# Score products of one attention unit from 128-row contractions, and a head's keys split in one operation

### What does this kernel compute?

```python
# attention: q, k, v of (4 batches, 8 heads, 576 rows, 64)
scores = scale * np.matmul(q, k.transpose(0, 1, 3, 2))
kth = np.partition(scores, -32, axis=-1)[..., -32:-31]
scores = np.where(scores >= kth, scores, -1000000000.0)
scores = scores - np.max(scores, axis=-1, keepdims=True)
attn = np.exp(scores)
attn = attn / (np.sum(attn, axis=-1, keepdims=True) + 1e-09)
x = np.matmul(attn, v)                     # then laid out as 2304 tokens x 512
# first layer: w_in 512 x 2048, w_out 2048 x 512
h = x @ w_in
y = (h - np.tanh(h)) @ w_out
# second layer, the same shapes
h = y @ w2_in
out = np.where(h > 0.0, h, np.exp(np.minimum(h, 0.0)) - 1.0) @ w2_out
```

### Which lines change?

The keys are laid out otherwise. Both halves of the partitions are now loaded with all 576 keys of a head. ScalarE writes the high part of rows 64 to 127 into a buffer (`under`, one of it) whose rows 0 to 63 hold zeros; GpSimd subtracts that buffer from the loaded keys, so that the result has the high parts in rows 0 to 63 and the rests in rows 64 to 127. The queries, which stand twice in the partitions, are split as before. A score unit is now four matmuls of 128 rows: `q_hi` and `q_lo` against either half of the keys (so rest with rest is also added). A head's splits come at most one in a slot, ScalarE makes its splits of q and k after the tanh and the copy of the transposed weights, and the x tiles are copied out of PSUM straight into the ring that holds `xT_lo`.

```diff
--- before.py
+++ after.py
@@ -126,6 +126,7 @@
     QRING = 3
     RAW = 4
     SCORES = 5
+    KEPT = 1
     qgroups = []
     q_of = {}
     for u in units:
@@ -156,8 +157,11 @@
             k_load_slot.setdefault(last_use[b - 1, h] - 1, []).append((b, h))
     k_order = sorted(first_use, key=lambda bh: (first_use[bh], bh))
     k_split_slot = {}
-    for n, bh in enumerate(k_order):
-        k_split_slot.setdefault(first_use[bh] - 3, []).append(n)
+    slot = T
+    for n, (b, h) in reversed(list(enumerate(k_order))):
+        freed = last_use[b - 1, h] + 1 if b > 0 else -1
+        slot = max(min(first_use[b, h] - 3, slot - 1), freed)
+        k_split_slot.setdefault(slot, []).insert(0, n)
     q_blanks = [n for n, group in enumerate(qgroups) if group[0].tail]
     k_split_of = {bh: n for n, bh in enumerate(k_order)}
     v_load_slot = {}
@@ -197,6 +201,7 @@
 
         xt_at = at[0]
         xt_hi = place("xT_hi", [P, KC, RING * P], F32R)
+        xt_raw = place("xT_raw", [P, KC, RING * P], offset=at[0])
         xt_lo = place("xT_lo", [P, KC, RING * P], F32R)
         xt_end = at[0]
         y_turned = place("yT_of_tiles", [P, KC, RING * P], offset=xt_at)
@@ -213,14 +218,14 @@
 
 
         attention_at = at[0]
-        keys_hi, keys_lo, keys_raw = place_split("kT_halves", [P, H, HALF])
+        keys_raw = place("kT_raw", [P, H, S], offset=at[0])
+        keys = place("kT_high_low", [P, H, S], F32R)
+        under = place("zeros_over_kT_high", [P, KEPT, S], F32R)
         vals = place("v_rows", [P, FULL + 1, PAIRS, 2 * D])
         q_hi, q_lo, q_raw = place_split("qT_twice", [P, QRING, 2 * P])
         sc = place("scores", [P, SCORES, S])
         wk = place("work", [P, 2, S])
         pt = place("weights_T", [P, 2, FULL + 1, P])
-        tail_raw = place("tail_xT", [P, KC, P])
-        tile_raw = place("tile_xT", [P, KC, P])
         attention_end = at[0]
 
 
@@ -253,6 +258,7 @@
         w_in = [sem(f"w_in{i}") for i in range(2 * FB)]
         blank_set, ident_set, floor_set, zeros_set, power_set = (
             sem("blank_set"), sem("ident_set"), sem("floor_set"), sem("zeros_set"), sem("power_set"))
+        under_set = sem("under_set")
         w_high, w_split = sem("w_high"), sem("w_split")
         scored, copied, folded, bounded = sem("scored"), sem("copied"), sem("folded"), sem("bounded")
         chain, chain_late = sem("chain"), sem("chain_late")
@@ -367,8 +373,7 @@
                 if b > 0:
                     sp.wait_ge(scored, last_use[b - 1, h] + 1)
                 for half in (0, 1):
-                    sp.dma_start(keys_raw[half * D:half * D + D, h, :], kT[b][:, h, half * HALF:(half + 1) * HALF]
-                                 ).then_inc(k_in[h], DMA)
+                    sp.dma_start(keys_raw[half * D:half * D + D, h, :], kT[b][:, h, :]).then_inc(k_in[h], DMA)
 
             def load_v(b, j):
                 if b > 0:
@@ -481,19 +486,25 @@
                 if u.t < RAW:
                     pe.wait_ge(q_in[n % QRING], 2 * DMA)
                     pe.wait_ge(k_in[u.head], 2 * DMA)
-                    products = ((q_raw, keys_raw),)
-                else:
-                    pe.wait_ge(q_split, n - Q_RAW + 1)
-                    pe.wait_ge(k_split, k_split_of[u.batch, 2 * u.pair + 1 if u.tail else u.head] + 1)
-                    products = ((q_hi, keys_hi), (q_hi, keys_lo), (q_lo, keys_hi))
-                after(pe, copied, u.t)
-                after(pe, folded, 2 * u.t)
-                parts = ((0, 2 * u.pair), (1, 2 * u.pair + 1)) if u.tail else ((place_, u.head),)
-                terms = [(e, h, l, r) for e, h in parts for l, r in products]
-                for i, (e, h, l, r) in enumerate(terms):
+                    after(pe, copied, u.t)
+                    after(pe, folded, 2 * u.t)
                     for half in (0, 1):
                         rows = slice(half * D, half * D + D)
-                        mm = pe.matmul(ps[:, half, 0:HALF], l[rows, n % QRING, e * P:(e + 1) * P], r[rows, h, :],
+                        mm = pe.matmul(ps[:, half, 0:HALF], q_raw[rows, n % QRING, place_ * P:(place_ + 1) * P],
+                                       keys_raw[rows, u.head, half * HALF:(half + 1) * HALF], start=True, stop=True)
+                    mm.then_inc(scored, 1)
+                    return
+                last = k_split_of[u.batch, 2 * u.pair + 1 if u.tail else u.head]
+                pe.wait_ge(q_split, n - Q_RAW + 1)
+                pe.wait_ge(k_split, last + 1)
+                pe.wait_ge(copied, u.t)
+                pe.wait_ge(folded, 2 * u.t)
+                parts = ((0, 2 * u.pair), (1, 2 * u.pair + 1)) if u.tail else ((place_, u.head),)
+                terms = [(e, h, q) for e, h in parts for q in (q_hi, q_lo)]
+                for half in (0, 1):
+                    for i, (e, h, q) in enumerate(terms):
+                        mm = pe.matmul(ps[:, half, 0:HALF], q[:, n % QRING, e * P:(e + 1) * P],
+                                       keys[:, h, half * HALF:(half + 1) * HALF],
                                        start=(i == 0), stop=(i == len(terms) - 1))
                 mm.then_inc(scored, 1)
 
@@ -646,7 +657,8 @@
             def k_high_part(n):
                 b, h = k_order[n]
                 sc_e.wait_ge(k_in[h], (b + 1) * 2 * DMA)
-                high(keys_hi[:, h, :], keys_raw[:, h, :]).then_inc(k_high, 1)
+                after(sc_e, k_split, n - KEPT + 1)
+                high(under[D:P, n % KEPT, :], keys_raw[D:P, h, :]).then_inc(k_high, 1)
 
             def copy_scores(u):
                 sc_e.wait_ge(scored, u.t + 1)
@@ -675,22 +687,20 @@
             def copy_x(u):
                 e = event_of[u.t]
                 sc_e.wait_ge(attended, e + 1)
+                tile = R + u.batch // 2 if u.tail else u.tile
+                cols = x_columns(tile)
+                if u.pair == 0 and seq_of[tile] >= RING:
+                    sc_e.wait_ge(h_done, (seq_of[tile] - RING) // GN * FC + FC)
                 if u.tail:
-                    half = u.batch % 2
-                    if u.pair == 0 and half == 0 and u.batch > 0:
-                        sc_e.wait_ge(x_split, seq_of[R + u.batch // 2 - 1] + 1)
-                    to = tail_raw[:, u.pair, half * D:(half + 1) * D]
-                    high(to, ps[:, B_OUT, 0:D]).then_inc(x_out, 1)
+                    at_col = cols.start + u.batch % 2 * D
+                    high(xt_raw[:, u.pair, at_col:at_col + D], ps[:, B_OUT, 0:D]).then_inc(x_out, 1)
                 else:
-                    if u.pair == 0 and u.tile > 0:
-                        sc_e.wait_ge(x_split, seq_of[u.tile - 1] + 1)
-                    high(tile_raw[:, u.pair, :], ps[:, B_OUT, 0:P]).then_inc(x_out, 1)
+                    high(xt_raw[:, u.pair, cols], ps[:, B_OUT, 0:P]).then_inc(x_out, 1)
 
             def x_high_part(tile):
                 sc_e.wait_ge(x_out, event_of[last_unit_of[tile]] + 1)
                 after(sc_e, y_saved[seq_of[tile] % RING], seq_of[tile] // RING * DMA)
-                raw = tail_raw if tile >= R else tile_raw
-                high(xt_hi[:, :, x_columns(tile)], raw[:, :, :]).then_inc(x_high, 1)
+                high(xt_hi[:, :, x_columns(tile)], xt_raw[:, :, x_columns(tile)]).then_inc(x_high, 1)
 
             def tanh_step(i):
                 sc_e.wait_ge(h_done, i + 1)
@@ -744,14 +754,14 @@
                 if y_in.get(s - 1, 0) % FC == FC - 1:
                     for j in range(GN):
                         copy_y(y_in[s - 1] // FC, j)
+                if s in h_in:
+                    tanh_step(h_in[s])
+                if exped_u:
+                    copy_turned(exped_u)
                 if s in q_split_slot:
                     q_high_part(q_split_slot[s])
                 for n in k_split_slot.get(s, ()):
                     k_high_part(n)
-                if s in h_in:
-                    tanh_step(h_in[s])
-                if exped_u:
-                    copy_turned(exped_u)
                 for n in w_slot.get(s, ()):
                     w_high_part(n)
                 if at_last(s - 1) in Y_AT:
@@ -866,6 +876,7 @@
 
             nc.vector.memset(best[:, :, 0:1], 0.0).then_inc(floor_set, 1)
             nc.vector.memset(vals[0:P - REST, FULL, :, :], 0.0).then_inc(zeros_set, 1)
+            nc.vector.memset(under[0:D, :, :].bitcast(F32), 0.0).then_inc(under_set, 1)
             for s in range(-1, LAST + 1):
                 new, old, exped_u = unit(s), unit(s - 1), unit(s - 2)
                 if new:
@@ -937,8 +948,8 @@
             def x_low_part(tile):
                 po.wait_ge(x_high, seq_of[tile] + 1)
                 cols = x_columns(tile)
-                raw = tail_raw if tile >= R else tile_raw
-                nc.gpsimd.tensor_tensor(xt_lo[:, :, cols], raw[:, :, :], xt_hi[:, :, cols], ALU.subtract).then_inc(x_split, 1)
+                nc.gpsimd.tensor_tensor(xt_lo[:, :, cols], xt_raw[:, :, cols], xt_hi[:, :, cols], ALU.subtract
```

(6 more changed lines are left out.)

### Where does the old version spend its time?

How to read it: one execution, slowest core, us unless ns; L and a number is a source line. 1 busy time by engine, 2 the same in 40 slices (tenths; PEclk the granted TensorE clock), 3 DMA queues, 4 the chain that set the end, 5 groups by cost and what they waited for, 6 DMA issues and landing times.

```text
span 1182.0 us, 24639 instructions
## 1 busy us (share of the span) xinstructions
PE 1134.0 (96%) x8552; PEld 995.0 (84%) x8552; DVE 807.9 (68%) x2255; ACT 727.5 (62%) x1741; POOL 596.0 (50%) x941
## 2 busy tenths in 40 slices
PE   4678999999999999999999999999999999999997
PEld 2556999999999999999999999988888888888886
DVE  7999999999999999999999992546422222223121
ACT  4888889788888888888888874444322222222221
POOL 3898668676668667677666662022222222222221
PEclk9757999999999999999999999999999999999999
DMA  5430022001121010121100102530020020010000
GB/s 154 144 121 15 11 60 68 20 15 32 26 74 43 15 33 11 34 64 50 33 15 15 32 2 90 179 125 1 1 72 1 1 72 1 1 54 1 1 37 18
DMA packets 53034, 51.39 MB, mean 43 GB/s; under 512 B 9136, under 2 KB 40368, under 8 KB 52912
## 3 DMA queue, kind: packets, MB, share of 16 engines
q1 hardware_dynamic: 52912, 49.83, 14.4%
HBM read 40.37 MB, written 9.44 MB: 42 GB/s over the span
## 4 chain that ended last, share of the span: by engine, by line
PE 92%; DVE 3%; issue 2%; POOL 2%; ACT 0%; DMA 0%; SPq 0%; POOLq 0%; DVEq 0%
PE ps L543 20%; PE ps L561 17%; PE ps L578 17%; PE ps L599 17%; PE ps L522 8%; PE ps L496 7%; PE ps L507 5%; DVE best L833 1%; PE ps L508 1%; DVE work L841 1%; POOL w_out_lo L935 1%; DVE work L813 1%; POOL scores L973 0%; POOL w_in_lo L935 0%; ACT scores L654 0%
## 5 line engine op out<-in xcount | busy, mean ns | idle before, releaser
L833 DVE MAX8 best<-work 128x8 f32<-128x288 f32 x576 | 320.1, 597 | 0.1
L1020 POOL TENSOR_TENSOR elu_lo<-elu_h,elu_hi 128x512 fp32r<-128x512 f32 x72 | 92.8, 1289 | 357.9 <-ACT elu_hi L633 357.9
L841 DVE MATCH_REPLACE8 work<-best,work 128x288 f32<-128x288 f32 (+1 forms) x432 | 232.1, 542 | 0.0
L915 DVE TENSOR_SCALAR exp_h<-exp_h 128x512 f32<-128x512 f32 x72 | 30.8, 428 | 239.9 <-ACT exp_h L774 239.9
L543 PE MATMUL ps<-xT_hi,w_in_hi 128*128 128x256 f32 x576 | 177.0, 307 | 0.0
L561 PE MATMUL ps<-gT_hi,w_out_hi 128*128 128x256 f32 x576 | 173.0, 300 | 0.4 <-DVE gT_lo L864 0.4
L774 ACT ACTIVATE exp_h<-ps 128x512 f32<-128x512 f32 x72 | 43.0, 597 | 199.0 <-PE ps L578 199.0
L543 PE MATMUL ps<-xT_lo,w_in_hi 128*128 128x256 f32 x576 | 163.5, 284 | 0.0
L543 PE MATMUL ps<-xT_hi,w_in_lo 128*128 128x256 f32 x576 | 163.2, 283 | 0.0
L561 PE MATMUL ps<-gT_hi,w_out_lo 128*128 128x256 f32 x576 | 162.3, 282 | 0.0
L561 PE MATMUL ps<-gT_lo,w_out_hi 128*128 128x256 f32 x576 | 161.9, 281 | 0.0
(11 more groups left out here) (74 smaller groups left out, 2804.6 us busy)
## 6 DMA issues: line engine op xcount, KB each, us to landing
qT_twice_raw<-qT SPq DMA_DIRECT2D x128, 64.0 KB, 2.3
w_in_raw<-w_in SPq DMA_DIRECT2D x8, 1024.0 KB, 5.2
w_out_raw<-w_out SPq DMA_DIRECT2D x8, 1024.0 KB, 5.5
kT_halves_raw<-kT SPq DMA_DIRECT2D x64, 72.0 KB, 2.4
ffn_yT<-yT_of_tiles SPq DMA_DIRECT2D x18, 256.0 KB, 2.7
v_rows<-v SPq DMA_DIRECT2D x16, 256.0 KB, 2.9
yT_raw<-ffn_yT SPq DMA_DIRECT2D x4, 1024.0 KB, 6.1
out<-out_rows SPq DMA_DIRECT2D x16, 256.0 KB, 2.5
```

The lines of the kernel that those rows point to most:

```text
L833: nc.vector.max(best[:, u.t % 3, 1 + n * EIGHT:1 + (n + 1) * EIGHT], row(u, n)).then_inc(done, 1)
L841: nc.vector.match_replace(row(u, n), best[:, u.t % 3, 1 + n * EIGHT:1 + (n + 1) * EIGHT], row(u, n), LOWEST).then_inc(chain if n < 2 else ...
```

### What were the times without the change?

| what | value |
|---|---|
| median of 3 runs | 1182.12 us (1182.08 to 1182.56) |
| the profiled execution | 1183.97 us, span 1182.0 us |
| TensorE busy | 1134.0 us, 96% of the span |
| VectorE busy | 807.9 us, 68% |
| ScalarE busy | 727.5 us, 62% |
| GpSimd busy | 596.0 us, 50% |
| chain that ended last | PE 92%, DVE 3%, issue 2%, POOL 2% |
| GpSimd, a subtraction of 512 elements a row | 1289 ns |

### What happened to the run time?

Faster: a run takes 0.6% less time than it did.

The changed kernel takes 1174.75 us (median of 4 runs, 1173.61 to 1176.24) where the kernel before took 1182.10 beside it: a ratio of 0.994, 95% interval 0.9927 to 0.9953. It is faster, by 7.4 us and not by 23.

What follows compares the result with a forecast made beforehand. TensorE was taken as the bound from slot 20 to 143; 22 to 35 us saved there, less VectorE taking over, smaller tail gains and about 0.5 us at the start, gave 23 us: 1159 us, range 1148 to 1174.

Steps and rivals of the forecast that it cites:

- the multiplication of an ordinary unit's saving by 124: Scores and h steps, slots 20 to 143: 0.18 to 0.28 us saved a unit, 22 to 35 us over 124 units.
- mostly into its idle time: GpSimd's split of the keys grows from 0.81 to about 1.45 us in 32 slots, mostly while GpSimd is idle.
- TensorE bounds the stage from slot 20 on: Slots 20 to 143: TensorE busy 100.00 of 100 us, VectorE behind it at 93.20.
- the 64-row score matmuls cost the h step behind them 0.21 us: h step takes 1.63 us against 1.42 for y's same twelve matmuls; the change from 64 to 128 rows loses 0.21.
- the scores behind a y step 0.19 us: Six old score matmuls take 0.59 us against 0.40 in pairs; the 0.19 lost at the start is saved behind y.
- The strongest way to a slower kernel: Stage-change losses stay, so four unpaired matmuls add 0.13 us to each of 124 slots: 1198 us; slower given 0.09.
- the tails: Tail units, said only to gain less than ordinary units; no size given.
- VectorE sets the pace before slot 20: Before slot 20 VectorE is busy 48.12 of 50 us, so nothing TensorE saves there counts.
- the doubled load of the keys: At the start, twice the key bytes delay the kernel by about 0.5 us.
- VectorE cut the gain off: VectorE needs some 4.5 to 4.6 us of a 4.88 us slot, so takes over before all of 0.28 is gained.

### Why the forecast had the direction right and the gain three times too large

The forecast was a gain of 23 us (1159 us, 1148 to 1174); the changed kernel took 1174.75 us, 7.4 us less than before. The gain comes from TensorE's h steps, as forecast. Two steps of the forecast failed: the multiplication of an ordinary unit's saving by 124, and the term that put the longer split of the keys "mostly into its idle time", at no cost.

**The cause of the gain was right.** The prediction said that TensorE bounds the stage from slot 20 on, that the 64-row score matmuls cost the h step behind them 0.21 us and the scores behind a y step 0.19 us, and that 128-row matmuls would save both, although they can't run in pairs. In the changed kernel the twelve matmuls of the h step take 1.42 us instead of 1.63, the scores 0.53 us behind a y step (0.60 before) and 0.72 us behind the product with v (0.59 before), each as forecast to 0.01 us. With only TensorE's score matmuls put back to 64 rows, all else as changed, the kernel took 1188.19 us and the h step 1.63 us again: these matmuls are worth 13 us of the changed kernel's time. The Trainium skill, "TensorEngine Tiling (Array Packing)", section "Key Properties", says that changing the tiling mode drains TensorE; the traces of both kernels agree in so far as each such change costs time, 0.19 to 0.21 us here. The strongest way to a slower kernel, that these losses would stay, fell with it.

**The sum over the units was too large.** The prediction took the saving of 0.18 to 0.28 us of ordinary units for all 124 slots, 22 to 35 us, and forecast 23 net. For ordinary units the lower value was the right one: the product with v is made in 64-column tiles, so the scores behind it lose their 0.19 us as before, and such a slot gains only 0.08 us (5.44 to 5.36), the others 0.27 (4.19 to 3.92). And 32 slots with tail units (64 rows of each of two heads) gain almost nothing: 0.05 us where a tail's product with v is made, 0.13 where a tail's scores follow a y step, and a loss of 0.08 where they follow the product with v, since eight unpaired matmuls take 1.06 us. The prediction named the tails and gave them no number. Without any stall the 120 slots from 22 to 141 are worth 16.7 us. The line of the forecast that failed here is the multiplication by 124: 16.7 us instead of 22 to 35.

**GpSimd's longer split was not free.** The prediction put its growth from 0.81 to about 1.45 us (it is 1.43) "mostly into its idle time". This was the other error, about as large. The prediction read that VectorE sets the pace before slot 20. It does so in a part of the start only: the chain of the kernel before is GpSimd alone from 48 to 72 us, and GpSimd was busy 45.93 of 50 us between 50 and 100 us, in a row that the prediction itself used for VectorE alone. With 0.6 us more in a slot that also holds two splits of the first layer's weights, GpSimd is the limit from 36 to 68 us: the work of unit 12 comes 4.5 us later than before, of which 0.56 us are the doubled load of the keys, which was forecast. With TensorE's score matmuls put back it came 4.3 us later too, so they are not what holds the start. The first h step came 4.8 us late, and about 2 us of that were given back when TensorE's clock rose, because a part of slot 20 then lay behind the rise, where before it had ended by then; that was luck. Later, in the 26 slots around the key splits, TensorE waits 4.6 us in sum. One of these waits, in the changed kernel's chain:

```profile
372.58 1.43 POOL kT_high_low L968
...
374.65 1.25 POOL xT_lo L951
375.90 0.69 POOL gT_raw L988
...
376.69 0.76 POOL scores L984
...
377.49 0.66 PE ps L518 x4
```

The subtraction of the keys meets a split of x in one slot of GpSimd, the scaling of the weights comes behind both, and TensorE's transposes wait for it.

**What the new split costs.** With GpSimd's subtraction alone cut from 576 to 288 columns the kernel took 1172.56 us, 9.3 us below the kernel before; with two buffers for the high parts instead of one, at 528 columns, 1172.58 beside 1173.19 us, no difference. With both, and ScalarE's copy at 288 columns too (it had grown from 452 to 682 ns, for which the prediction had no term), it took 1170.08 us beside 1182.98 of the kernel before, and the stalls of the later slots fell from 4.6 to 0.7 us. Which of the two, the second buffer or ScalarE's shorter copy, brought the step beyond GpSimd's length is not shown. The price of the new split in the changed kernel is some 4 to 6 us: 12.9 us below the kernel before without it and 7.4 with it, 4.3 us between the spans of the two profiles. The work of unit 12 came 2.4 of the 4.5 us sooner; 1.5 us more are beyond the late load and have no cause shown here.

**ScalarE's order was taken for a side matter, and it holds the change together.** In the changed kernel ScalarE makes its splits of q and k behind the tanh and the copy of the transposed weights, no longer ahead of them. The prediction gave this no term. Alone in the old kernel it is worth nothing (1182.96 beside 1181.71 us). In the changed kernel, with the old order put back, the time was 1205.90 us, 31 us more: the high part must wait until GpSimd has finished the head before, and in the middle of ScalarE's slot that wait holds up the tanh and the copy of the transposed weights, for which TensorE waits. With two buffers (at 528 columns) the old order cost only 3.7 us (1176.28 against 1172.58). Moving the splits to the end of the slot is what makes a single buffer affordable.

**VectorE did not take over.** The prediction let VectorE cut the gain off, since it needs 4.5 to 4.6 us of a slot. With the short split and two buffers VectorE was busy 98.08 of 100 us (300 to 400 us) and the slots still had their 3.93 and 5.37 us. It took nothing.

The account in the traces is then: 16.7 us from TensorE's shorter slots, less 5.2 of stalls, less 2.7 of a later start, which leaves 8.8 of the 8.9 us between the spans. The main cause of the result is the change between 64-row and 128-row matmuls that TensorE no longer makes at the h step. That it is 7 us and not 23 has three parts: some 6 us are the overestimated sum over the slots (16.7 instead of 23), 4 to 6 us the longer split of the keys on GpSimd and ScalarE, and the rest a later start and small stalls that stayed when the split was short (1.9 and 1.2 us in that kernel's trace), of which only the 0.56 us of the key loads have a cause. The medians lie 7.4 us apart and the two profiled spans 8.9, so the parts are good to 1 or 2 us.

### What carries over to other kernels?

Look in the chain of waits for a stage whose first matmuls cost more than the same matmuls elsewhere: a change of the rows or columns in use may be the reason, and a layout without it can win although its own matmuls take longer. Before a longer operation is put on an engine that is idle on average, look at the fullest slots of that engine, stage by stage, at what else falls into them, and at whose work stands in the chain there. When a buffer is made single, its wait has to come where nothing that others need stands behind it; count the units of each kind apart before a saving is multiplied.

### What did the runs show of the hardware?

A wait can cost TensorE more than its own length. In the changed kernel with ScalarE's old order put back TensorE stood for 2.44 us, and the product with v behind it took 2.40 us instead of 1.24. The stretch of 345 to 385 us of that kernel has a granted clock of 0.91 where the changed kernel has 1.00:

```profile
345.00:385.00 40.00, 35.26 (x292) 33.53 (x291) 31.66 (x98) 31.14 (x74) 27.55 (x43) 0.91 0.27 73
```

So TensorE fell from 2.4 to 1.2 GHz for a part of it, and some of the 31 us of that kernel are the clock and not the wait. An estimate of the most that it can be: the granted clock was 0.95 between 300 and 400 us and 0.98 between 500 and 600, against 1.00 in the changed kernel, which is the work of some 7 us at the full clock.
